# Triangular inverses on GpSimd: sets of two chunks, or of four with a whole system in each partition

## The diff under test

The sets hold 2, 2, 4, 4, 4, 4, 2, 2 chunks. In those of four, each of 128 partitions holds one whole system, the elimination works in place in t_pair with all rows, and load and store move 4 KB a partition. The small sets stay as they were. Odd and even sets have their own scratch tensors, t_sb has four slots of a pair of chunks instead of two of a set, and the rings RA and RN (slots of a_t and n_t) have one slot less. x_sb and e_end are allotted elsewhere in SBUF. A set is loaded once its last chunk is stored and the set two before has been taken.

```diff
-    RE, RA, RN, RK, RR, RV = 12, 11, 10, 12, 2, 2
+    RE, RA, RN, RK, RR, RV = 12, 10, 9, 12, 2, 2
...
-        t.t_sb = sb("t_sb", [P, 2, 2, 2, 4, C])
+        t.t_sb = sb("t_sb", [P, 4, 2, 2, 4, C])
...
+        SPLIT, WHOLE = 2, 4
+        SIZE = [SPLIT, SPLIT] + [WHOLE] * ((NC - 8) // WHOLE) + [SPLIT, SPLIT]
+        FIRST = [sum(SIZE[:g]) for g in range(SETS + 1)]
+        LOAD_AT = [max(FIRST[g + 1], FIRST[g - 2] + LAG - 1 if g >= 2 else 0) for g in range(SETS)]
...
             def load_set(g):
-                sp.wait_ge(m_out, 64 * (g + 1))
+                sp.wait_ge(m_out, 32 * FIRST[g + 1])
+                if SIZE[g] == WHOLE:
+                    sp.dma_start(t_pair[:, g % 2], in_scratch(m_pairs, g)).then_inc(m_in, 16)
+                    return
...
-                    if at == 1 and g < 2:
+                    if s == LOAD_AT[g]:
                         load_set(g)
...
-                    if s != first_chunk(g) + LAG - 1:
+                    if s != FIRST[g] + LAG - 1:
                         continue
                     sp.wait_ge(elim, ELIM[g + 1])
...
+                    if SIZE[g] == WHOLE:
+                        sp.dma_start(in_scratch(t_pairs, g), t_pair[:, g % 2]).then_inc(t_out, 16)
+                    else:
...
                     sp.wait_ge(t_out, T_OUT[g + 1])
-                    if g >= 2:
-                        sp.wait_ge(p_full, first_chunk(g - 1))
+                    if FIRST[g + 1] > 8:
+                        sp.wait_ge(p_full, FIRST[g + 1] - 8)
+                    pairs = SIZE[g] // 2
+                    slot = FIRST[g] // 2 % 4
                     for be, bi in SIDES:
                         q = 2 * be + bi
-                        sp.dma_start(t_sb[q * C:(q + 1) * C, g % 2].rearrange("p u c q t -> p (u c q) t"),
-                                     in_scratch(t_pairs, g)[be * C:(be + 1) * C].rearrange("(n x) s t -> x s n t", x=2)[bi]).then_inc(t_in, 16)
-                    if g + 2 < SETS:
+                        sp.dma_start(t_sb[q * C:(q + 1) * C, slot:slot + pairs].rearrange("p g u c q t -> p (g u c q) t"),
+                                     in_scratch(t_pairs, g)[be * 16 * SIZE[g]:(be + 1) * 16 * SIZE[g]].rearrange("(n x) s t -> x s n t", x=2)[bi]).then_inc(t_in, 16)
+                    if g + 2 < SETS and LOAD_AT[g + 2] == s > FIRST[g + 3]:
                         load_set(g + 2)
...
-                mine, pivot = t_half[:, g % 2], t_pair[:, g % 2]
+                split = SIZE[g] == SPLIT
+                pivot = t_pair[:, g % 2]
+                mine = t_half[:, g % 2] if split else pivot
...
-                for half in range(2):
+                for half in range(2 if split else 0):
...
-                    n, m = C - 1 - s, (s + 1) // 2
+                    n, m = C - 1 - s, (s + 1) // 2 if split else s
...
+                if not split:
+                    pool.memset(mine.rearrange("p i t -> p (i t)")[:, ::C + 1], 1.0).then_inc(elim, 1)
+                    continue
```

More of the change, by code:

```diff
@@ L42, in attention_memory @@
         t.a_t = sb("a_t", [P, RA, 4, 2, 2, C])
+        t.x_sb = sb("x_sb", [P, H, D])
+        t.e_end = sb("e_end", [P, RE, 16])
         t.kb_n = sb("kb_n", [P, RK, 2, 4, 2, D])
@@ L45, in attention_memory @@
         t.r_t = sb("r_t", [P, RR, 2, 4, 2, 2, 2, C])
-        t.t_sb = sb("t_sb", [P, 2, 2, 2, 4, C])
+        t.t_sb = sb("t_sb", [P, 4, 2, 2, 4, C])
         t.t_half = sb("t_half", [P, 2, C // 2, C])
         t.vp = sb("vp", [P, RV, 2, H, HP])
-        t.x_sb = sb("x_sb", [P, H, D])
         t.z = sb("z", [P, 2, H, HP])
@@ L56, in attention_memory @@
         t.e_inv = sb("e_inv", [P, 16])
-        t.e_end = sb("e_end", [P, RE, 16])
         t.ident = sb("ident", [P, P])
@@ L205, in attention_part, with counts @@
         y_out = sem("y_out")
[L206 to L213, removed]
+        SPLIT, WHOLE = 2, 4
+        SIZE = [SPLIT, SPLIT] + [WHOLE] * ((NC - 8) // WHOLE) + [SPLIT, SPLIT]
+        SETS = len(SIZE)
+        FIRST = [sum(SIZE[:g]) for g in range(SETS + 1)]
+        assert FIRST[SETS] == NC
+        def counts(split, whole):
+            return [sum(split if n == SPLIT else whole for n in SIZE[:g]) for g in range(SETS + 1)]
+        ELIM = counts(2 * (C - 2) + 4, 2 * (C - 2) + 1)
+        T_OUT = counts(32, 16)
+        M_IN = counts(32, 16)
+        T_IN = counts(64, 64)
+        m_more = nc.dram_tensor("m_more", tuple(m_dram.shape), F32, kind="Internal").ap()
+        t_more = nc.dram_tensor("t_more", tuple(t_dram.shape), F32, kind="Internal").ap()
+        m_pairs = [x.rearrange("n c s t -> (n c) s t") for x in (m_dram, m_more)]
+        t_pairs = [x.rearrange("n c s t -> (n c) s t") for x in (t_dram, t_more)]
         x_t = bass.AP(x_dram.tensor, x_dram.offset, ap=[[S * H * D, B], [S, H * D], [1, S]])
@@ L228, in set_of @@
         def set_of(u):
-            return u // 2, u % 2
-        def first_chunk(g):
-            return 2 * g
+            g = max(g for g in range(SETS) if FIRST[g] <= u)
+            return g, u - FIRST[g]
         def in_scratch(scratch, g):
-            return scratch[g % 2 * HP:g % 2 * HP + HP]
+            return scratch[g % 2][0:32 * SIZE[g]]
+        LOAD_AT = [max(FIRST[g + 1], FIRST[g - 2] + LAG - 1 if g >= 2 else 0) for g in range(SETS)]
         def last_use(u):
@@ L338, in _ @@
                     for be in range(2):
-                        n0 = be * C + at * 16
+                        n0 = (be * SIZE[g] + at) * 16
                         sp.dma_start(in_scratch(m_pairs, g)[n0:n0 + 16].rearrange("n s t -> s n t"),
@@ L364, in _ @@
                         sp.wait_ge(t_in, T_IN[g - 1])
-                    for half in range(2):
-                        sp.dma_start(in_scratch(t_pairs, g).rearrange("n (i x) t -> x n i t", x=2)[half],
-                                     t_half[half * HP:(half + 1) * HP, g % 2]).then_inc(t_out, 16)
+                    if SIZE[g] == WHOLE:
+                        sp.dma_start(in_scratch(t_pairs, g), t_pair[:, g % 2]).then_inc(t_out, 16)
+                    else:
+                        for half in range(2):
+                            sp.dma_start(in_scratch(t_pairs, g).rearrange("n (i x) t -> x n i t", x=2)[half],
+                                         t_half[half * HP:(half + 1) * HP, g % 2]).then_inc(t_out, 16)
                     sp.wait_ge(t_out, T_OUT[g + 1])
-                    if g >= 2:
-                        sp.wait_ge(p_full, first_chunk(g - 1))
+                    if FIRST[g + 1] > 8:
+                        sp.wait_ge(p_full, FIRST[g + 1] - 8)
+                    pairs = SIZE[g] // 2
+                    slot = FIRST[g] // 2 % 4
                     for be, bi in SIDES:
                         q = 2 * be + bi
-                        sp.dma_start(t_sb[q * C:(q + 1) * C, g % 2].rearrange("p u c q t -> p (u c q) t"),
-                                     in_scratch(t_pairs, g)[be * C:(be + 1) * C].rearrange("(n x) s t -> x s n t", x=2)[bi]).then_inc(t_in, 16)
-                    if g + 2 < SETS:
+                        sp.dma_start(t_sb[q * C:(q + 1) * C, slot:slot + pairs].rearrange("p g u c q t -> p (g u c q) t"),
+                                     in_scratch(t_pairs, g)[be * 16 * SIZE[g]:(be + 1) * 16 * SIZE[g]].rearrange("(n x) s t -> x s n t", x=2)[bi]).then_inc(t_in, 16)
+                    if g + 2 < SETS and LOAD_AT[g + 2] == s > FIRST[g + 3]:
                         load_set(g + 2)
@@ L451, in _ @@
                 for s in range(1, C - 1):
-                    n, m = C - 1 - s, (s + 1) // 2
+                    n, m = C - 1 - s, (s + 1) // 2 if split else s
                     p_v = prod[:, 0:m * n].rearrange("p (j t) -> p j t", t=n)
-                    pool.wait_ge(elim, done)
+                    if done:
+                        pool.wait_ge(elim, done)
                     pool.tensor_tensor(p_v, mine[:, 0:m, s:s + 1].to_broadcast([P, m, n]),
@@ L791, in _ @@
                     for h in range(H):
-                        g, at = set_of(units_of(c)[h // 4])
                         for be, bi in SIDES:
@@ L795, in _ @@
                             rows = slice(be * HP + C, be * HP + 2 * C)
-                            last = pe.matmul(p0[rows, bi, h * D:(h + 1) * D], t_sb[quad, g % 2, at, par, h % 4, :], x_sb[quad, h, :],
+                            last = pe.matmul(p0[rows, bi, h * D:(h + 1) * D], t_sb[quad, c // 2 % 4, h // 4, par, h % 4, :], x_sb[quad, h, :],
                                              start=True, stop=True)
```

## The program it belongs to

```python
for t in range(S):                                   # r, k, v, w, a, b: (4, 8, 768, 40)
    y[:, :, t] = einsum('bhd,bhde->bhe', r_t, state)
    Sa = einsum('bhde,bhe->bhd', state, a_t)
    state = state * w_t[..., None] - einsum('bhd,bhe->bhde', Sa, b_t) + einsum('bhd,bhe->bhde', v_t, k_t)
...                                                  # then two gated layers on y
```

## Where the time went without the edit

| | |
|---|---|
| median of 3 runs | 861.56 us (856.98 to 866.85) |
| span of the profiled execution (its own time is not listed apart from it) | 854.3 us |
| recurrent stage | to about 432 us |
| PE busy, 100 to 300 us | 42.76 to 46.54 us of each 50 |
| POOL busy, 100 to 300 us | 41.62 to 42.06 us of each 50 |
| DMA share, 0 to 50, 100 to 150, 250 to 300 us | 1.04, 0.87, 0.65 |
| packets, all queues | 255,326, of them 245,568 under 512 B |

### Its profile

How to read it: one execution, slowest core, us unless ns; L and a number is a source line. 1 busy time by engine, 2 the same in 40 slices (tenths; PEclk the granted TensorE clock), 3 DMA queues, 4 the chain that set the end, 5 groups by cost and what they waited for, 6 DMA issues and landing times.

```text
span 854.3 us, 30420 instructions
## 1 busy us (share of the span) xinstructions
PE 778.7 (91%) x13477; PEld 721.5 (84%) x13477; DVE 509.4 (60%) x754; ACT 387.6 (45%) x521; POOL 363.5 (43%) x815
## 2 busy tenths in 40 slices
PE   4869888888999997788799999999999999999998
PEld 4767777777888886777688999999999999999998
DVE  5987567556657653323258469633796247853485
ACT  2223433433344434343356267721777118661285
POOL 5288888888888888885002100112002120030200
PEclk9899999999999997889999999999999999999999
DMA  8999789587596644643251010100101001110001
GB/s 112 154 140 145 113 115 132 107 115 121 107 122 111 134 96 94 169 74 68 72 166 34 1 38 19 47 1 1 38 19 47 1 1 38 30 36 1 1 0 47
DMA packets 255326, 61.23 MB, mean 72 GB/s; under 512 B 245568, under 2 KB 250588, under 8 KB 255196
## 3 DMA queue, kind: packets, MB, share of 16 engines
q1 hardware_dynamic: 183548, 46.83, 29.4%
q10 hardware_dynamic: 71648, 12.46, 10.4%
HBM read 45.10 MB, written 14.16 MB: 69 GB/s over the span
## 4 chain that ended last, share of the span: by engine, by line
PE 80%; issue 6%; SPq 4%; DVE 3%; ACT 3%; DMA 2%; ACTq 1%; DVEq 0%
PE p L1069 42%; PE p L710 15%; PE p L872 4%; PE p L809 4%; PE p L819 3%; PE p L1161 3%; PE p L838 2%; SPq L288 2%; PE p L732 2%; PE p L776 2%; PE p L857 2%; PE p L796 1%; DMA stage<-in_w_dram 1%; ACT s_sb L491 1%; SPq L265 1%
## 5 line engine op out<-in xcount | busy, mean ns | idle before, releaser
L458 POOL TENSOR_TENSOR t_half<-t_half,prod 128x30 f32<-128x30 f32 (+4 forms) x360 | 143.2, 398 | 28.2
L455 POOL TENSOR_TENSOR prod<-t_half,t_pair 128x30 f32<-128x30 f32 (+4 forms) x360 | 140.2, 389 | 28.2
L1384 POOL TENSOR_TENSOR big<-stage,big 128x1024 fp32r<-128x1024 f32 x12 | 28.8, 2400 | 236.8 <-DVE stage L1324 236.8
L1069 PE MATMUL p<-xs,w 128*128 128x384 f32 x560 | 110.1, 335 | 0.0
L1069 PE MATMUL p<-wsg_hi,big 128*128 128x384 f32 x384 | 98.6, 335 | 1.9 <-ACT stage L1223 1.5
L1069 PEld LDWEIGHTS p<-xs,w 128*128 128x128 f32 x560 | 98.5, 188 | 0.3
L1069 PE MATMUL p<-wo,big 128*128 128x320 f32 x576 | 87.3, 309 | 0.0
L1069 PEld LDWEIGHTS p<-wo,big 128*128 128x128 f32 x576 | 85.3, 188 | 1.2 <-issue 1.2
L1069 PEld LDWEIGHTS p<-wsg_hi,big 128*128 128x128 f32 x384 | 69.5, 188 | 2.8 <-ACT stage L1223 2.2
L1394 POOL TENSOR_TENSOR tmp<-xs 128x768 f32<-128x768 f32 x8 | 14.6, 1850 | 118.0 <-DVE big L1288 118.0
L627 DVE TENSOR_TENSOR ar_sb<-p,mask 128x512 f32<-128x512 f32 x24 | 16.6, 691 | 70.5 <-PE p L809 70.5
(11 more groups left out here) (153 smaller groups left out, 1626.5 us busy)
## 6 DMA issues: line engine op xcount, KB each, us to landing
t_pair<-m_scratch SPq DMA_DIRECT2D x24, 256.0 KB, 4.3
vp<-in_v_dram ACTq DMA_DIRECT2D x96, 40.0 KB, 4.0
raw_r<-in_r_dram SPq DMA_DIRECT2D x48, 80.0 KB
x_scratch<-y_t ACTq DMA_DIRECT2D x48, 80.0 KB
out_dram<-stage SPq DMA_DIRECT2D x11, 320.0 KB, 2.3
m_scratch<-n_t SPq DMA_DIRECT2D x48, 64.0 KB, 3.1
t_scratch<-t_half SPq DMA_DIRECT2D x24, 128.0 KB
t_sb<-t_scratch SPq DMA_DIRECT2D x48, 64.0 KB
```

Source lines behind the costliest of these rows:

```text
L455: pool.tensor_tensor(p_v, mine[:, 0:m, s:s + 1].to_broadcast([P, m, n]), pivot[:, s:s + 1, s + 1:C].to_broadcast([P, m, n]), ALU.mult).the ...
L458: pool.tensor_tensor(mine[:, 0:m, s + 1:C], mine[:, 0:m, s + 1:C], p_v, ALU.add).then_inc(elim, 1)
L1069: last = pe.matmul(out_of(p, half), l, r, start=step == 0 and first, stop=step == steps - 1 and not part)
L1384: pool.tensor_tensor(dst, src, hi.bitcast(F32), ALU.subtract).then_inc(sem_, 1)
```

## Expected

TensorE, not GpSimd, was taken to set the pace in the recurrent stage. 861.6 us plus 5 for one wait at chunk 4, minus 2.5 for fewer packets, gave 864.1 us, range 851 to 871.

## Measured

About level: a run takes 0.43% more time than it did.

| | kernel before | changed kernel |
|---|---|---|
| median, 20 runs each | 858.5 us (855.41 to 866.85) | 863.17 us (858.16 to 867.76) |
| span of the profiled execution | 854.3 us | 861.6 us |
| ratio to before, first comparison | | 1.0043, 95% interval [1.0023, 1.0063] |
| ratio to before, second comparison (12 runs against 23) | | 1.0016 [0.9998, 1.0034] |

A forecast was written before the change was run, and what follows sets the result against it.

The forecast's parts named there:

- GpSimd is off the path: Recurrent stage: TensorE sets the pace; GpSimd looks saturated, yet its result is always there in time.
- The length of a set of four: GpSimd's elimination: 60 operations with 9,920 elements, 38 us instead of 60 for the same chunks in sets of two.
- The 88 us that GpSimd was to save: GpSimd over four large sets: 88 us saved, none of it on the path.
- The wait at chunk 4: TensorE at chunk 4: inverses arrive at about 142 us against a need at 136.6, one wait of about 5 us.
- The chain behind it: From the first set of four's end at 132.2 us: 4.8 us to pulls, 1.9 issue, some 3 to land.
- The relief from fewer packets: Whole-row stores and t_pair load without duplicates may shorten a few TensorE short stalls, 2 to 4 us in all.
- The smaller rings and the layout are free: Rings RA and RN: the smaller rings still free their slots before they are needed.
- The slack of the later sets: Sets of four after the first: 60 us for 38 us of work, so they arrive early.

## Review

### Why the prediction was right, and which terms of it were off

The prediction was 864.1 us, a rise of 2.5 us or 0.3%, within 1%. Measured was a ratio of 1.0043 and, in a second comparison, 1.0016: right.

**The main cause.** The change saves work on an engine that nobody waits for, and delays one result that somebody does. GpSimd's busy time fell from 363.5 to 295.9 us, and none of it came back: with half of the elimination left out of the kernel before, the time stayed at 1.0013 [0.9977, 1.0049]. In exchange TensorE now stands idle before the matmuls of chunk 4 on the inverses in t_sb, for 1.67 and 4.63 us in two profiled executions of the changed kernel, where it had not waited before. With the product worked out twice in that set alone the wait was 19.47 us and the time 1.0216 [1.0154, 1.0278]: what this set is late by is mostly paid.

That this wait is the whole of the 0.2 to 0.4% is argued and not shown. With half the elimination steps left out of the sets of four, so that the first of them ends in time, the same kernel took 0.9979 [0.9951, 1.0007] and 1.0011 [0.9975, 1.0048] of the time before. The first of these stands beside 1.0016 [0.9998, 1.0034] for the changed kernel on the same chip, and the intervals overlap.

**GpSimd is off the path: shown.** It was said that GpSimd, busy without a break, is still always early. With half of its elimination left out of the kernel before, the time stayed the same (1.0013), while GpSimd idled 161.1 us ahead of its loads instead of 23.8. What told this ahead of the run was the distance between two groups of matmuls at chunk 4: 1.75 us from one group to the next, filled by the transposes between. In the whole stage of that trace TensorE has no wait for t_sb. Full slices of an engine only say that it has a queue.

**The length of a set of four: right.** 38 us were worked out from two operations (0.22 us at 15 elements, 0.41 at 128); the set took 38.6, from 95.10 to 133.7 us. The 88 us that GpSimd was to save over four such sets are there as well: 67.6 us of busy time, and about 19 us of the short gaps between its operations (56.4 us before, 37.4 after).

**The wait at chunk 4: right, by terms that were off both ways.** 5 us were forecast: arrival at about 142 us against a need at 136.6. The arrival was right, 141.07 and 142.01 us in the two executions, though the set ended 1.5 us later than the forecast 132.2. The chain behind it was taken as 4.8 us to the pulls, 1.9 of issue and about 3 of landing. From store to pulls it took 2.9 us (133.75 to 136.61) and 4.1, the issue 2.3 and 2.2, and the last pull landed 2.1 us after its issue ended. The need was later than forecast, at 139.4 and 137.4 us, so the wait was 1.67 and 4.63 us. In the first execution part of that delay is another wait for t_sb, 3.07 us at chunk 0, ahead of any set of four; a run of the kernel before with half its steps has 0.69 us there, so some wait at that place is not peculiar to the change. A cost that the forecast did not have is the one behind the wait: after 4.63 us of idleness the next four groups of matmuls took 2.3 us longer than in the other execution, mostly at the lower clock.

**The relief from fewer packets: of the right size, not shown by itself.** 2.5 us were forecast. With half the steps left out of the sets of four the ratios were 0.9979 [0.9951, 1.0007], 1.0011 [0.9975, 1.0048] and, with the first set of four at chunk 8, 0.9968 [0.9935, 1.0002]: 0.9 us more to 2.7 us less. No interval excludes zero. Storing the inverses of the sets of four in rows of 128 B brings 15,936 packets back and took 1.0062 [1.0026, 1.0098], but it also touches the one store on the path: 5.3 us to the pulls against 2.9 and 4.1. TensorE's short stalls without a wait, which were to shrink, sum to 41.3 to 44.0 us between 60 and 440 us in three executions with sets of two, and to 33.3 to 45.3 in ten with sets of four; the means are 2.8 us apart, but the spread is larger. That the sum of the forecast came out so close owes something to chance: its two small terms, 5 and 2.5 us, are each of the size of the noise.

**The smaller rings and the layout are free: shown within the noise.** With all of the change kept but every set of two chunks the ratio was 1.0007 [0.9981, 1.0034].

**The slack of the later sets: mis-sized, without consequence here.** They were said to have 60 us for 38 us of work. They have less, as a set of four is loaded only when its fourth chunk is stored. The load of the second one left at 141.70 us, its first operation began at 146.51, the result was stored at 186.17 and used at 203.47. The first set needed 7.3 us from its store to its use (133.75 to 141.07), so the second had about 10 us to spare: some 54 us from load to latest store, 5 of them for the load. 8 us more work in each of the three later sets still cost nothing beyond the change (1.0034). Anyone who makes these sets longer by more will meet that limit.

**Still open.** Moving the first set of four from chunk 4 to chunk 8 takes the wait away and yet took 1.0033 [0.9998, 1.0069] and 1.0050 [1.0036, 1.0064], the latter more than the changed kernel's 1.0016 on the same chip. The same order with half the steps took 0.9968, so it is the length of its sets or GpSimd's work in them, and not the transfers. No row shows where the time goes, as TensorE's waits for t_sb sum to 0.9 us there. So the wait at chunk 4 is real, but it is not all that longer sets can cost, and its share in the 0.2 to 0.4% stays open.

### What to carry to other kernels

An engine that is busy in every slice need not be the pace: look at the consumer, and see whether the rows in front of its first use leave a gap. Twice the batch halves the number of operations and with it their fixed cost, but delays the first result of each batch by the whole batch, so check the first batch against its first use, not the average. Letting the batches grow later is no sure remedy: with the first set of four at chunk 8 the wait was gone and the time was not (1.0050). Mind also that a bigger batch can be loaded only when its last part is there.

### What the runs showed of the hardware

A GpSimd addition on 238 elements took 0.65 us or 1.45, a product on 240 elements 0.62 us or 1.08: the longer ones met certain VectorE operations. Timelines of the changed kernel, GpSimd at 111 to 122 us and VectorE at 109 to 128 us:

```profile
111.02 1.45 POOL L480 TENSOR_TENSOR t_pair<-t_pair,prod 128x238 f32<-128x238 f32 x1
112.54 0.62 POOL L477 TENSOR_TENSOR prod<-t_pair 128x240 f32<-128x240 f32 x1
...
114.01 1.08 POOL L477 TENSOR_TENSOR prod<-t_pair 128x240 f32<-128x240 f32 x1
...
116.58 0.65 POOL L480 TENSOR_TENSOR t_pair<-t_pair,prod 128x238 f32<-128x238 f32 x1
...
118.73 0.60 POOL L477 TENSOR_TENSOR prod<-t_pair 128x228 f32<-128x228 f32 x1
```

```profile
110.69 1.33 DVE L661 TENSOR_TENSOR_SCAN e_scan<-w_fore,stage 128x512 f32<-128x512 f32 x1
...
113.64 0.97 DVE L673 TENSOR_TENSOR z<-z,e_end 128x640 f32<-128x640 f32 x1
114.54 0.35 DVE L682 COPY p<-stage 128x192 f32<-128x192 f32 x1
114.92 1.31 DVE L685 TENSOR_TENSOR_SCAN r_scan<-w_back,p 128x192 f32<-128x192 f32 x3
...
118.86 1.02 DVE L722 TENSOR_TENSOR e_t<-e_scan,e_inv 128x512 f32<-128x512 f32 x1
```

The long one, 1.45 us instead of 0.65, began while the scan with both inputs in SBUF ran and ended 0.45 us after it (112.47 and 112.02 us); the one of 1.08 us lies beside z times e_end, which also has two. The scan of r_scan, whose second input is in PSUM, stretches none. The Trainium skill's "SBUF — State Buffer", section "Who interferes with whom", says that a VectorE instruction with two SBUF inputs contends with a GpSimd instruction that reads SBUF, the later one being blocked; the traces agree. It works the other way too: VectorE's operation on e_t, with two SBUF inputs, began at 118.86 us, while a GpSimd product ran, and took 1.02 us, where the one at 134.45 us, with GpSimd idle, took 0.69. Its 16 instances took 758 ns in the mean before, 814 and 848 in the two executions after, and 715 with half of the steps left out. That is 0.9 to 1.4 us in all between before and after, not small beside the change in time. But in the kernel before with half its steps the mean fell to 710 ns and the time did not fall (1.0013), so there is no sign that it is paid.
